# At most three input transfers in flight during the attention stage of a fused attention and gated-MLP kernel

## What was changed

Ahead of every load of the order from the fourth on, the sync engine now also waits until the load three places earlier has landed. The two pieces of the first unit's queries and keys count as one load; its wait is on the semaphore of the second piece. The transfers after the attention's order (the small vectors, the chunks from `C_O` on, the results) are issued as before.

```diff
+IN_FLIGHT = 3
...
-            for what, n in load_order():
+            def landed(what, n):
+
+                if what == "qk":
+                    sp.wait_ge(qk_in[n % QK_RING], 16 * (n // QK_RING + 1))
+                elif what == "v":
+                    sp.wait_ge(v_in[n % V_RING], 16 * (n // V_RING + 1))
+                else:
+                    sp.wait_ge(raw_in[RAW_SLOT[n]], 16 * RAW_TIMES[n])
+
+            order = load_order()
+            for k, (what, n) in enumerate(order):
+                if k >= IN_FLIGHT:
+                    landed(*order[k - IN_FLIGHT])
                 {"qk": load_qk, "v": load_v, "chunk": load_chunk}[what](n)
```

## What the kernel has to compute

```python
# attention: batch 2, 8 heads, 768 positions, 64 per head; chunk 32, left 16, right 8, 8 memory keys
for c in range(nc):
    k_full = np.concatenate([mem_k, k[:, :, l_start:r_end]], axis=2)
    v_full = np.concatenate([mem_v, v[:, :, l_start:r_end]], axis=2)
    scores = scale * np.matmul(q_c, k_full.transpose(0, 1, 3, 2))
    a = softmax(scores)                       # with 1e-9 added to the sum
    out[:, :, c_start:c_end] = np.matmul(a, v_full)
# block 1: d_model 512, d_ff 1024
h = gelu_tanh(x @ w_in); u, v = halves(h)
v_n = (v - mu) / np.sqrt(var + 1e-06) * g_ln
gated = u * (np.einsum('ts,bsd->btd', w_sg, v_n) + b_sg)
x = x + gated @ w_out
# block 2: d_ff 1024
h = relu(x @ w_in); conv = depthwise_conv3(h, conv_w)
return h * sigmoid(conv) @ w_out
```

## The kernel as it stood

| what | value |
|---|---|
| time, median of 3 runs | 329.31 us (329.15 to 329.71) |
| the profiled execution, its own time | 329.49 us |
| its span in the profile | 327.3 us |
| TensorE busy | 322.2 us (98%) |
| VectorE, ScalarE, GpSimd busy | 174.4, 146.0, 114.5 us |
| TensorE's share of the chain that ended last | 96% |
| bytes moved | 28.04 MB |

### One profiled run, no edit

The page is one execution under the profiler, slowest core; times in us unless marked ns, Lnnn a source line. Parts: engine busy times, 40 slices in busy tenths (PEclk is TensorE's granted clock), DMA queues, the critical chain, the costliest instruction groups (busy, mean ns, idle before and its releaser), DMA issues.

```text
span 327.3 us, 6556 instructions
## 1 busy us (share of the span) xinstructions
PE 322.2 (98%) x2754; PEld 294.4 (90%) x2754; DVE 174.4 (53%) x266; ACT 146.0 (45%) x250; POOL 114.5 (35%) x132
## 2 busy tenths in 40 slices
PE   8999999999999999999999999999999999999996
PEld 4677888888889999999999999999999988888886
DVE  1555455554298489965434335899999970000000
ACT  2666554555677560000022226988888841010101
POOL 3666452223189887743388770000000000000000
PEclk9999999999999999999999999999999999999999
DMA  7986566452040002110013221111110002010101
GB/s 275 409 323 249 191 234 216 156 184 86 3 114 0 2 0 60 39 33 2 0 32 98 64 65 20 34 46 32 32 35 0 0 8 91 32 66 32 64 32 67
DMA packets 11262, 28.04 MB, mean 86 GB/s; under 512 B 1504, under 2 KB 1760, under 8 KB 11232
## 3 DMA queue, kind: packets, MB, share of 16 engines
q1 hardware_dynamic: 11232, 27.61, 24.6%
HBM read 24.46 MB, written 3.15 MB: 84 GB/s over the span
## 4 chain that ended last, share of the span: by engine, by line
PE 96%; POOL 1%; issue 1%; ACT 1%; DVE 0%; POOLq 0%; ACTq 0%
PE psum L412 85%; PE psum L503 4%; PE psum L472 3%; PE psum L488 2%; PE psum L512 2%; PE psum L448 1%; POOL wu_r L356 1%; DVE x_r L654 0%; DVE x_r L652 0%; POOL p_sb L977 0%; ACT wu_r L345 0%; ACT at_sb L775 0%; POOL warm L957 0%; ACT ob L943 0%; ACT x_f L782 0%
## 5 line engine op out<-in xcount | busy, mean ns | idle before, releaser
L412 PE MATMUL psum<-y_r,i_hi 128*128 128x384 f32 x256 | 64.9, 334 | 0.0
L412 PE MATMUL psum<-sg_r,vn_r 128*128 128x384 f32 x288 | 50.1, 334 | 0.0
L412 PEld LDWEIGHTS psum<-sg_r,vn_r 128*128 128x128 f32 x288 | 49.9, 188 | 0.0
L412 PEld LDWEIGHTS psum<-y_r,i_hi 128*128 128x128 f32 x256 | 46.2, 188 | 0.0
L412 PE MATMUL psum<-y_r,i_lo 128*128 128x384 f32 x128 | 42.8, 334 | 0.0
L892 ACT ACTIVATE y_r<-yw 128x384 fp32r<-128x384 f32 x16 | 8.4, 526 | 62.4 <-DVE yw L717 62.4
L412 PE MATMUL psum<-x_r,wu_r 128*128 128x384 f32 x192 | 35.9, 339 | 0.0
L412 PE MATMUL psum<-wv_r,x_r 128*128 128x512 f32 x144 | 35.3, 394 | 0.1
L412 PE MATMUL psum<-gated_r,wo_r 128*128 128x384 f32 x192 | 33.4, 334 | 0.0
L412 PEld LDWEIGHTS psum<-gated_r,wo_r 128*128 128x128 f32 x192 | 33.3, 188 | 0.0
L412 PEld LDWEIGHTS psum<-x_r,wu_r 128*128 128x128 f32 x192 | 33.0, 188 | 0.2
(11 more groups left out here) (86 smaller groups left out, 538.0 us busy)
## 6 DMA issues: line engine op xcount, KB each, us to landing
raw<-weights SPq DMA_DIRECT2D x29, 256.0 KB, 2.6
qk_sb<-qk SPq DMA_DIRECT2D x11, 656.0 KB, 6.3
v_sb<-v_win SPq DMA_DIRECT2D x12, 512.0 KB, 4.4
result<-ob SPq DMA_DIRECT2D x11, 256.0 KB, 2.0
raw_e<-weights SPq DMA_DIRECT2D x8, 256.0 KB, 6.8
qk_sb<-qk SPq DMA_DIRECT2D x2, 328.0 KB, 3.1
b_bc<-b_sg SPq DMA_DIRECT2D x1, 384.0 KB, 4.2
result<-ob SPq DMA_DIRECT2D x2, 128.0 KB, 1.8
```

The source lines that it names most:

```text
L412: last = nc.tensor.matmul(psum[0:m, bank, 0:n], stat(a, t), mov(b, t), start=(t == 0 and i == 0), stop=(t == tiles - 1 and i == 2))
```

## On the chip

Run time went up by 0.96%.

The changed kernel takes 332.41 us (median; 331.3 to 333.76) against 329.47 us before, a ratio of 1.0096 with a 95% interval of 1.0074 to 1.0118: 0.7 to 1.2% slower, beyond the predicted range. The profiled execution took 332.03 us with a span of 329.8 us; the span before was 327.3 us.

A forecast was written before the change was run, and what follows sets the result against it. The prediction took the kernel as bound by the PE almost throughout, with loads mattering only if they land after their first reader is ready. 329.3, less 0 to 0.3, plus 0 to 0.5, taken as even: 329.3 us, range 328.7 to 330.8.

The forecast's parts named there:

- Later loads are held by their rings, not by the three ahead: Loads behind chunks 2 and 3 and the first values: the added waits were taken not to be what holds them.
- late semaphores: Loss term in the sum: 0 to 0.5 us added for semaphores that come late.
- the landings of chunks 2 and 3 and of the first values: Chunks land at 11.2 to 12 us, read at 13.20; first values by an estimated 11 to 12.5, read at 12.79.
- The gain of up to 0.3 us: First unit's scores, 1.11 us against 0.79 later: a possible wait for its second piece that fewer queued transfers could return.
- The strongest way to the other side: Loads keep 6.8 us, chunk 2 lands at 15.4, 2.2 us after its reader; kernel takes 331.5 us; slower given 0.21.

## Review

### Why the prediction was wrong

The main cause of the slowdown of 0.96% is that the waits on loads 4 to 14 of the order starve the transfer engines in a stretch where they were full, so that loads land after TensorE needs them. With the waits on those loads alone the kernel took 333.24 us (ratio 1.011); with the waits on all the others alone it took 329.44 us (ratio 0.9999). From 7 to 10 us the engines moved 66 GB/s instead of 400, and by 16 us 3.94 MB instead of 5.45.

**"Later loads are held by their rings, not by the three ahead": false, and the step that failed.** The prediction put the delay of every load behind chunk 3 at nothing and left at most 0.5 us for late semaphores; the profiled execution lost 2.5 us. The third unit's queries and keys had their buffer free at about 6 us and went out at 6.01 us before. With the cap they go out at 12.01 us. A chain of landings led there: the first values waited until 8.43 us for the second unit to land, and this load until 12.01 us for the first values. TensorE then waited 1.27 us for it. Chunk 4 went out at 16.66 instead of 9.85 us; its split held GpSimd, and TensorE waited another 1.30 us for the third unit's softmax rows. The prediction checked the landings of chunks 2 and 3 and of the first values, and stopped one load short. Those it checked were in time, though by less than it said: chunks 2 and 3 landed at 12.69 and 13.31 us, not at 11.2 to 12, because it took the 2.6 us of the later transfers for those of the start.

**The deeper fault is the unit of the estimate.** Landings were worked out as issue plus a duration, as if transfers were independent. The trace of before already gave the limit: a busy share of 1.0 at about 400 GB/s from 7 to 16 us. Where transfers are bound by bandwidth, 3 us of near idleness are about 1 MB (3 us times 334 GB/s less), and what is queued behind is late by up to the time that those bytes take, an estimated 2.5 us at 400 GB/s. Freeing only the third unit's load from its wait moved its issue to 10.33 us and its scores from 16.78 to 15.86 us, and the kernel still took 332.52 us. Freeing only the first values gave 332.54 us. Five in flight instead of three gave 329.84 us, ratio 1.0008 (0.9986 to 1.0031), with 337 GB/s from 7 to 10 us. The missing bytes alone do not set the loss: with only the wait of the first values kept, the deficit at 16 us was as large, but the loads behind were free to keep the engines at over 400 GB/s, and the kernel took 330.78 us.

That a gap opens at each wait fits what the Trainium skill says in "DMA: Bandwidth & Descriptors", section "Anatomy of one DMA — SWDGE (gpsimd) path": part of a transfer's time is fixed and does not grow with its size. The page describes another issue path than this kernel's; here the trace shows the issue at 8.43 us after the engines had fallen under 100 GB/s at about 7, and full flow only at 10 us. It does not part a fixed time from a slow last stretch, since a little was still moving until the landing.

**The two late loads are not priced apart.** With a single wait kept, ahead of the first values, TensorE waited 1.31 us for the third unit, chunk 4 was in time, and the kernel took 330.78 us, ratio 1.0035 (1.0014 to 1.0056); its profile also has an unexplained stop of 0.83 us. With the waits kept on loads 4 to 10, so that chunks 4 to 7 were free, it took 331.49 us, ratio 1.0047, where those on loads 4 to 14 gave 1.011. That difference cannot be read as the price of the late chunks: four of the second kernel's seven executions ran at a lowered clock (next paragraph), and its other three have a median of 331.39 us. An attempt to delay chunk 4 alone did not make it late (329.41 us). In the profile of the change the waits of 1.27 and 1.30 us make up nearly all of its 2.5 us (slower fillers added 0.4 us before them, and about as much came back behind them); the price of each load by itself stays open.

**A cost that was not thought of: the granted clock.** In the executions of the four kernels that kept most of the start's waits (the change, the waits on loads 4 to 14 alone, and the two with one load freed), the mean granted clock over the span was 0.995 in 12 of 23 (two of the change's five). Their median is 333.54 us; that of the other 11, which read 0.999 or 1.000, is 331.39 us, still about 2 us above before. Of the kernel before none of 54 executions was below 0.999. One profile shows it directly: after TensorE had stood 1.76 us for the third unit's data, the granted clock was 0.50, the level of 1.2 GHz, from 18 to 20 us, and a tile took 4.58 us instead of 3.02. A lowered clock thus goes with about 2 us more in about half of the executions. That the idle time lowers the clock is read from the runs and not tested by one: no kernel filled the gap with work to hold it. The kernel with one wait and the one with waits on loads 4 to 10 stood 1.31 and 1.03 us there in their profiles and showed no lowered mean in 17 executions; how long the others stood in their slower executions is known from one profile alone.

**The gain of up to 0.3 us did not exist.** It was read from the first unit's scores, 1.11 us against 0.79, as a wait for the second piece. In the timeline, which counts them as 1.18 us before, they took 1.19 us with the cap. In the profile with the first values' wait alone taken away they began earlier, at 4.52 us, and took 0.86 us with the same loads ahead, so the 0.3 us was hardly a wait for data. A slower TensorE in its first microseconds is the likelier reason, though not tested: in the profile of before the ten fillers ahead of these scores took 0.37 us each and the eight behind the second unit's 0.20 us each, at a granted clock shown as 1.00.

**The strongest way to the other side** had nearly the right size, 331.5 us against 332.41, but by luck: it let chunk 2 land at 15.4 us after 6.8 us of transfer, and chunk 2 landed at 12.69 us, in time.

### What to carry to other kernels

Before capping transfers in flight, look at the engines' GB/s in the stretch: where they are full, count bytes due by each reader's time, and ask whether the cap keeps enough queued while a landing is waited for. Ask, too, whether the loads behind such a gap are free to catch up. A shorter time from issue to landing (here 3.9 instead of 6.8 us) is no gain if the issue is later by more. And an idle gap of TensorE may have to be priced twice, by its length and by what the clock does behind it.

### What the runs showed of the hardware

- The wait for a landing outlasts the full flow of its bytes. In the kernel with the cap the second unit's queries and keys and chunks 0 and 1 were all that was in flight; the rate fell under 100 GB/s at about 7 us, then stayed at 27 to 123 GB/s until the landing was seen at 8.43 us, and full flow returned at about 10 us.
- The same load takes a different time to its reader with other loads around it. The third unit's load took 6.5 us from its issue at 9.83 to its reader's start at 16.35 us in the kernel with one wait, with six loads sent right behind it, and 4.8 us (12.01 to 16.78) with the cap. Whether the loads behind it or the first values still unfinished ahead of it made the difference is not shown.
- TensorE's speed in the first fillers after the first scores differs from profile to profile. The same 14 took from 2.63 to 3.15 us at a granted clock shown as 1.00. Each kernel has one profile, so chance and the kernel's own doing are not parted.
- In three kernels (five in flight, one wait kept, waits on loads 4 to 10) TensorE also stopped in the middle of a group of scores for 0.35 to 1.54 us with no semaphore behind it, as in this row of the kernel with five in flight. All five stops lie behind the 30th of the 64 matmuls of the fourth unit's scores or the 44th of the fifth's, so they belong to a place in the program. Their cause stays open.

```profile
28.03 0.41 PE L485 MATMUL psum<-qk_sb 64*32 64x64 f32 x20 [1.54 <-issue]
```
